# Two chained MLPs after an mLSTM cell: rounding work of the second MLP at other tiles, output copies and one product at other places

## The chip, the cores and the metric

The kernel runs on one core of a Trainium2 chip. The metric is device time in microseconds (us) of one execution. Before the change the median of three runs was 444.09 us (443.49 to 444.42).

The core has a matrix engine, TensorE (PE; its weight loads are listed as PEld), and three engines for elementwise work: VectorE (DVE), ScalarE (ACT) and GpSimd (POOL). SyncE (SP) issues DMAs here. Each engine works through its own list of instructions in order; semaphores tie the lists together.

## The reference

```python
# mLSTM cell, batch 2, 8 heads, 768 steps, head dim 40
for t in range(S):
    ...                               # gates; C, n: state and normalizer
    y[:, :, t] = o * h_tilde / max(|n q|, 1)
x = y.transpose(0, 2, 1, 3).reshape(1536, 320)
x = ((x @ w_a) * (x @ w_b)) @ w_out          # first MLP,  d_ff 1536
h = x @ w_in                                 # second MLP, d_ff 2048
out = maximum(0.01 * h, h) @ w_out2
```

All is float32 in and out. The kernel splits each operand of its MLP products into a rounded high part and a low part (what the rounding left), and adds the products of the parts.

## The kernel before, in words

**First MLP.** The attention part makes x in six chunks of 256 tokens. The first MLP runs over 48 tiles (`Tile(n)`, n below `TILES1`): four groups of columns (1, 1, 2 and 2 chunks, `SPANS1`), each over 12 blocks of 128 hidden features. The last group is tiles 36 to 47, of 512 tokens. For each tile PE does `project_in(t)` (16 matmuls, halves a and b, L1299) and then `project_out(t - 2)` (8 matmuls). Between them ACT copies half a (`copy_product`, L798), DVE multiplies (`gate`, L1051), ACT rounds the product (`hidden_high`, L804) and DVE takes the remainder (`hidden_low`, L1057). The two halves live in PSUM banks, so the a half of the next tile needs the copy of this one, and the b half needs its `hidden_low`. When a group is done (`Tile.last`), ACT's `copy_x1` and DVE's `add_x1` bring its output to SBUF as x1, and `project_out` of the next group's first tile waits for its banks.

**Second MLP.** It multiplies in a Strassen-like way with seven products for a pair of hidden blocks and two chunks of tokens. There are three groups of tokens (`N2`) and eight pairs (`NPAIR`), 24 steps in all: step n works on group n // 8 and pair n % 8. Each step has products 1, 6, 5, 2, 3, 7, 4 (four matmuls each, L1349), with sums of them on DVE (L1078 M1+M6, L1084 C12, L1091 second sum, L1097 C21, L1102 C22), copies of products 1 and 5 on ACT (L819, L825), the leaky ReLU and rounding on ACT (`hidden_high2` L834, `gate2` L840), the low part on DVE (`hidden_low2` L1108), and the output products (`project_out`, L1396, four token blocks of three matmuls) of the two hidden blocks of the step before. Product 4 reads what `second_sum` wrote to its bank's neighbour; product 7 adds to the bank that M1+M6 has read; product 3 writes to the bank that `copy_m5` has read.

**Operands of the second MLP.** Each pair of W (`("w", p)`) and each group of x1 (`("x", g)`) is loaded raw by SP (`load_w2(p)`, `load_ops(g)`, nine DMAs), gets four sums on POOL (`sums`, L628), and is then split: the left-over rows by `round_rest` on ACT (L809; for W also its output rows, L812) and `low_rest` on DVE (L1064, and L1069 for the output rows), the whole by `finish` on POOL (L634, L636). The raw W pairs lie over the weights of the first MLP, so `load_w2(p)` waits until the output of a certain tile has been computed:

```python
sp.wait_ge(p2_done, TILES1 - NT1 + min((p * PAIRW - 1) // W1C + 1, NT1))
```

For p = 1 this is the output of tile 37, for p = 2 and 3 those of tiles 39 and 41. `load_ops(1)` needs the x1 of the third group, which is copied in tile 37's turn.

In the tiles of `SHARED_AT` ACT and DVE do the left-over rows; the other pairs (4 to 7) and x group 2 are done wholly on POOL, by `prepare` (L643, L646), pair by pair with their output rows in `prepare_out` (L656, L658). `MADE` is the order in which the operands are made; all semaphores count by it. The order of the work is written out by hand: each engine has its loop over the tiles and then over the steps.

**Output.** The results of a group are copied from PSUM to `y_out` by ACT (token blocks 0 and 1, L856) and DVE (2 and 3, L1124) and stored by SP.

Of the kernel before, what the change touches and what calls it, by code (L numbers as in the profile page):

```python
# [6 lines left out]
F32 = mybir.dt.float32  # L7
# [40 lines left out]
N2 = NCH // 2  # L48
NI = 4
# [14 lines left out]
NPAIR = NT2 // 2  # L64
# [11 lines left out]

SHARED_AT = {36: ("w", 0), 37: ("x", 0), 39: ("x", 1), 41: ("w", 1), 43: ("w", 2), 45: ("w", 3)}
SHARED = 4
MADE = [*SHARED_AT.values(), *(("w", p) for p in range(SHARED, NPAIR)), ("x", N2 - 1)]

# [44 lines left out]
def build(nc, gates0_d, gates_row_d, gates_ch_d, qk_d, tok_d, o_d, w1_d, w2_d, out_d):  # L125
# [4 lines left out]
    with ctx:  # L130
# [313 lines left out]
        def _(sp):  # L444
# [106 lines left out]
            load_w2(0)  # L551
            load_ops(0)
            load_ops(1)
            for p in range(1, NPAIR):
                load_w2(p)
# [14 lines left out]
        def _(pool):  # L570
# [120 lines left out]
            finish(("w", 0))  # L691
            sums(("x", 1))
            finish(("x", 0))
            sums(("w", 1))
            finish(("x", 1))
            sums(("w", 2))
            finish(("w", 1))
            sums(("w", 3))
            finish(("w", 2))
            finish(("w", 3))  # L700
            for p in range(SHARED, NPAIR):
                prepare(("w", p))
                prepare_out(p)
# [3 lines left out]
        def _(act):  # L707
# [98 lines left out]
            def round_rest(what):  # L806
                _, _, mixed, rest, _ = parts(what)
                act.wait_ge(summed, 4 * MADE.index(what) + 4)
                act.activation(mixed, rest, ACT.Identity).then_inc(rest_rounded, 1)  # L809
                kind, p = what  # L810
                if kind == "w":
                    act.activation(w2_out(p, 0, 0, False, 2), w2_out(p, 1, 0, True, 2),  # L812
                                   ACT.Identity).then_inc(out_rounded, 1)
# [77 lines left out]
            for n in range(N2 * NPAIR):  # L891
                if n:
                    hidden_high2(2 * n - 1)
                copy_m1(n)
                if n:
                    gate2(2 * n - 1)
                copy_m5(n)
                if n == 1:
                    copy_x1(Tile(TILES1 - 1))
                elif n > 1 and n % NPAIR == 1:  # L900
                    copy_outputs(n // NPAIR - 1)
                hidden_high2(2 * n)
                gate2(2 * n)
            hidden_high2(2 * N2 * NPAIR - 1)
            gate2(2 * N2 * NPAIR - 1)
# [3 lines left out]
        def _(dve):  # L909
# [143 lines left out]
            def hidden_low(t):  # L1053
                dve.wait_ge(high_done, t.n + 1)
                if t.n >= 3:
                    dve.wait_ge(p2_done, t.n - 2)
                nc.vector.tensor_tensor(hl[:, t.n % 3, 0:t.size], banks[:, t.bank, 0:t.size],  # L1057
                                        hh[:, t.n % 3, 0:t.size].bitcast(F32), ALU.subtract).then_inc(low_done, 1)

            def low_rest(what):  # L1060
                _, _, mixed, rest, _ = parts(what)
                rows = low_rows(what)
                dve.wait_ge(rest_rounded, MADE.index(what) + 1)
                nc.vector.tensor_tensor(mixed[rows], rest[rows], mixed[rows].bitcast(F32),  # L1064
                                        ALU.subtract).then_inc(rest_split, 1)
                kind, p = what
                if kind == "w":
                    dve.wait_ge(out_rounded, p + 1)
                    nc.vector.tensor_tensor(w2_out(p, 1, 0, False, 2), w2_out(p, 1, 0, True, 2),  # L1069
                                            w2_out(p, 0, 0, False, 2).bitcast(F32), ALU.subtract).then_inc(out_split, 1)  # L1070
# [75 lines left out]
            for t in [Tile(n) for n in range(TILES1)]:  # L1146
                gate(t)
                hidden_low(t)
                if t.n in SHARED_AT:
                    low_rest(SHARED_AT[t.n])  # L1150
# [3 lines left out]
                attention(2 * t.n + 1)  # L1154
            for n in range(N2 * NPAIR):
                first_sum(n)
                if n:
                    hidden_low2(2 * n - 1)
                if n > 1 and n % NPAIR == 1:
                    copy_outputs(n // NPAIR - 1)  # L1160
                sum_c12(n)
                second_sum(n)
                if n == 1:
                    add_x1(Tile(TILES1 - 1))
                hidden_low2(2 * n)
                sum_c21(n)
                sum_c22(n)
            hidden_low2(2 * N2 * NPAIR - 1)
            copy_outputs(N2 - 1)

        @block.tensor
        def _(pe):
# [256 lines left out]
            for n in range(N2 * NPAIR):  # L1429
                before = [Tile(TILES1 + 2 * n + x) for x in (-2, -1)]  # L1430

                for m in (1, 6, 5, 2):
                    product(m, n)
                if n:
                    project_out(before[0], range(0, 1))
                else:
                    project_out(before[0])
                product(3, n)
                product(7, n)
                if n:  # L1440
                    project_out(before[0], range(1, NI))
                    project_out(before[1], range(0, 2))
                else:
                    project_out(before[1])
                product(4, n)
                if n:
                    project_out(before[1], range(2, NI))
            for n in range(TILES - 2, TILES):
# [53 lines left out]
```

## Time and profile before

| what | value |
|---|---|
| runs, median (lowest, highest) | 444.09 us (443.49, 444.42) |
| the profiled execution, its own time | 443.21 us |
| span of its records | 441.4 us |
| mean granted TensorE clock | 0.992 of full |
| PE busy | 424.9 us, 96% |
| DVE, ACT, POOL busy | 224.5, 194.0, 177.1 us |

The span runs from the first to the last instruction; the rest of the execution's time lies outside it. Busy shares are of the span. A row of the timeline gives start, duration, engine, line of the kernel, operation and operands, and in brackets how long the engine had been idle and what ended that.

### The profile page before, as it was taken

How to read it: one execution, taken by the hardware profiler on the slowest of the kernel's cores; microseconds unless marked ns; L12 is line 12 of the kernel's file. 1: busy time of each engine (PE TensorE's matmuls, PEld its weight loads, DVE VectorE, ACT ScalarE, POOL GpSimd, SP SyncE). 2: the span in 40 equal slices, each digit the busy share in tenths (PEclk: the TensorE clock that was granted, in tenths of full speed). 3: DMA queues.
4: the chain of work that ended last, by engine and by line, in shares of the span. 5: the costliest groups of instructions: out<-in, count | busy, mean ns of one | idle time of the engine just before them, and what ended most of it. 6: DMA issues, size and time to landing. Idle time of an engine off the chain costs nothing.

```text
span 441.4 us, 8341 instructions
## 1 busy us (share of the span) xinstructions
PE 424.9 (96%) x3231; PEld 387.9 (88%) x3231; DVE 224.5 (51%) x425; ACT 194.0 (44%) x407; POOL 177.1 (40%) x141
## 2 busy tenths in 40 slices
PE   8899999999999999998759999999999999999997
PEld 6799999999878888886548888999999999999996
DVE  5644848565355354455164443554445544454543
ACT  5669473633633522235113333543444434444442
POOL 0898932230230120064596589999019400000000
PEclk9999999999999999999969999999999999999999
DMA  6999235352061010131302243100031000010001
GB/s 186 388 328 385 78 87 217 87 237 70 11 242 39 30 33 2 51 124 59 113 0 79 77 142 120 50 1 2 1 95 61 0 2 1 1 60 1 1 1 61
DMA packets 14249, 38.90 MB, mean 88 GB/s; under 512 B 1770, under 2 KB 3754, under 8 KB 12930
## 3 DMA queue, kind: packets, MB, share of 16 engines
q1 hardware_dynamic: 13598, 37.21, 24.5%
q10 hardware_dynamic: 612, 1.16, 1.0%
q8 instruction: 26, 0.43, 0.4%
q14 instruction: 13, 0.11, 0.1%
HBM read 33.13 MB, written 2.05 MB: 80 GB/s over the span
## 4 chain that ended last, share of the span: by engine, by line
PE 84%; issue 3%; POOL 3%; SPq 3%; DVE 3%; DMA 2%; ACT 2%; ACTq 0%; DVEq 0%; POOLq 0%
PE banks L1316 26%; PE banks L1396 19%; PE banks L1349 18%; PE banks L1376 13%; PE banks L1186 3%; POOL x_raw L628 3%; PE banks L1223 2%; SPq L474 2%; DMA qk_buf<-qk 1%; PE banks L1212 1%; PE banks L1232 1%; DMA x_raw<-x 1%; PE banks L1198 1%; ACT x_parts L809 1%; PE banks L1242 1%
## 5 line engine op out<-in xcount | busy, mean ns | idle before, releaser
L1316 PE MATMUL banks<-x_parts,w_slots 128*128 128x256 f32 (+1 forms) x768 | 145.4, 343 | 7.5 <-DVE hidden_low L1057 3.7
L1316 PEld LDWEIGHTS banks<-x_parts,w_slots 128*128 128x128 f32 x768 | 121.0, 192 | 24.9 <-DVE hidden_low L1057 4.5
L1349 PE MATMUL banks<-x_parts,w_parts 128*128 128x256 f32 x672 | 92.4, 283 | 0.2 <-ACT m_copy L819 0.2
L1349 PEld LDWEIGHTS banks<-x_parts,w_parts 128*128 128x128 f32 x672 | 87.6, 191 | 0.7 <-ACT m_copy L819 0.4
L1396 PE MATMUL banks<-w_parts,hidden_high 128*128 128x320 f32 x348 | 79.0, 310 | 1.2 <-ACT y_out L856 0.9
L834 ACT ACTIVATE hidden_high<-banks 128x512 fp32r<-128x512 f32 x48 | 28.7, 598 | 90.2 <-DVE banks L1102 52.4
L1376 PE MATMUL banks<-hidden_high,w_slots 128*128 128x256 f32 (+1 forms) x240 | 64.9, 344 | 1.3 <-DVE x L1113 1.3
L1051 DVE TENSOR_TENSOR banks<-banks,a_copy 128x256 f32<-128x256 f32 (+1 forms) x48 | 27.1, 564 | 74.8 <-PE banks L1316 67.6
L1396 PEld LDWEIGHTS banks<-w_parts,hidden_high 128*128 128x128 f32 x348 | 56.9, 189 | 1.8 <-DVE hidden_low L1108 1.3
L1396 PE MATMUL banks<-w_parts,hidden_low 128*128 128x320 f32 x180 | 55.6, 309 | 0.0
L804 ACT ACTIVATE hidden_high<-banks 128x256 fp32r<-128x256 f32 (+1 forms) x48 | 23.5, 490 | 72.4 <-DVE banks L1051 69.2
L1376 PE MATMUL banks<-hidden_low,w_slots 128*128 128x256 f32 (+1 forms) x144 | 47.4, 336 | 0.0
L1376 PEld LDWEIGHTS banks<-hidden_high,w_slots 128*128 128x128 f32 x240 | 41.2, 190 | 6.8 <-DVE x L1113 1.7
L798 ACT ACTIVATE a_copy<-banks 128x256 f32<-128x256 f32 (+1 forms) x48 | 23.4, 487 | 48.8 <-PE banks L1316 48.8
L582 POOL TENSOR_SCALAR_AFFINE_SELECT weights<-weights 128x512 f32<-128x512 f32 x20 | 12.7, 635 | 78.3 <-ACT weights L713 78.3
L1108 DVE TENSOR_TENSOR hidden_low<-banks,hidden_high 128x512 fp32r<-128x512 f32 x48 | 33.2, 692 | 20.3 <-ACT banks L840 20.2
L628 POOL TENSOR_TENSOR w_raw<-w_raw 128x256 f32<-128x256 f32 x32 | 25.3, 791 | 41.6 <-DMA w_raw<-w 39.7
L1057 DVE TENSOR_TENSOR hidden_low<-banks,hidden_high 128x256 fp32r<-128x256 f32 (+1 forms) x48 | 26.8, 558 | 28.8 <-ACT hidden_high L804 26.6
L1396 PEld LDWEIGHTS banks<-w_parts,hidden_low 128*128 128x128 f32 x180 | 33.8, 188 | 0.0
L606 POOL TENSOR_TENSOR w_slots<-w_raw,w_slots 128x1088 fp32r<-128x1088 f32 x12 | 30.1, 2531 | 1.0 <-ACT w_slots L746 0.9
L1376 PEld LDWEIGHTS banks<-hidden_low,w_slots 128*128 128x128 f32 x144 | 27.3, 189 | 2.9
L628 POOL TENSOR_TENSOR x_raw<-x_raw 128x512 f32<-128x512 f32 x12 | 16.7, 1394 | 32.3 <-DMA x_raw<-x 31.6
(133 smaller groups left out, 494.4 us busy)
## 6 DMA issues: line engine op xcount, KB each, us to landing
w_raw<-w SPq DMA_DIRECT2D x12, 576.0 KB, 6.8
qk_buf<-qk SPq DMA_DIRECT2D x5, 1024.0 KB, 9.2
weights<-a_scratch SPq DMA_DIRECT2D x5, 1024.0 KB, 7.5
w_raw<-w SPq DMA_DIRECT2D x8, 512.0 KB, 3.8
w_raw<-w SPq DMA_DIRECT2D x7, 320.0 KB, 4.2
tok_buf<-tok SPq DMA_DIRECT2D x5, 336.0 KB, 3.3
tok_buf<-tok SPq DMA_DIRECT2D x5, 320.0 KB, 5.2
o_gate<-og SPq DMA_DIRECT2D x5, 320.0 KB, 2.9
```

Of the source, the lines that this page charges most:

```text
L606: nc.gpsimd.tensor_tensor(w1_part(j, 1, 0, W1L), w1_raw(j, W1L), w1_part(j, 0, 0, W1L).bitcast(F32), ALU.subtract).then_inc(w_ready, 1)
L628: nc.gpsimd.tensor_tensor(a, b, c, op).then_inc(summed, 1)
L798: act.activation(acp[:, 0:t.size], banks[:, 0, 0:t.size], ACT.Identity).then_inc(copy_done, 1)
L804: act.activation(hh[:, t.n % 3, 0:t.size], banks[:, t.bank, 0:t.size], ACT.Identity).then_inc(high_done, 1)
L834: act.activation(hh[:, k % 3], banks[:, h_bank(k), :], ACT.Prelu, alpha=SLOPE).then_inc(high2_done, 1)
L1051: nc.vector.tensor_tensor(h, h, a, ALU.mult).then_inc(gate_done, 1)
L1057: nc.vector.tensor_tensor(hl[:, t.n % 3, 0:t.size], banks[:, t.bank, 0:t.size], hh[:, t.n % 3, 0:t.size].bitcast(F32), ALU.subtract).then_ ...
L1108: nc.vector.tensor_tensor(hl[:, k % 3], banks[:, h_bank(k), :], hh[:, k % 3].bitcast(F32), ALU.subtract).then_inc(low2_done, 1)
L1316: ins = nc.tensor.matmul(banks[:, bank, 0:t.size], w, xs[:, xi, t.cols], start=(n == 0), stop=(n == len(terms) - 1))
L1349: ins = nc.tensor.matmul(banks[:, bank, 0:CT], operand(pair_r[p], P, pa, a), operand(ops_r[g % 2], CT, pb, b), start=(first and k == 0), s ...
L1376: ins = nc.tensor.matmul(out_tile(t, kc), lhs, rhs[:, 0:t.size], start=(clears and n == 0), stop=(t.last and n == len(pairs) - 1), skip_gr ...
L1396: ins = nc.tensor.matmul(banks[:, OUT[i], 0:DM], h[:, i * P:(i + 1) * P], w[part], start=(t.j == 0 and n == 0), stop=(t.last and n == 2))
```

## The change

Six edits, all of order and place; what is computed stays.

1. `SHARED_AT`: the left-over rows of x group 0 are done at tile 38 instead of 37; of x group 1 at tile 43 instead of 39, with DVE's part in two halves, the second at tile 44; of W pair 2 at tile 45 instead of 43 and of pair 3 at 46 instead of 45. Pairs 0 and 1 stay at 36 and 41. `MADE` follows.
2. SP: `load_w2(1)` ahead of `load_ops(1)`.
3. POOL: another order of `sums` and `finish`; for pairs 4 to 7 the left-over rows leave POOL (`prepare` becomes `sums` and `finish`). ACT and DVE do them after their other work of steps 1 to 4 of the second MLP (`SHARED_AT_PAIR`). The output rows of these pairs stay on POOL.
4. ACT: step 1 does copy_m1, hidden_high2, copy_m5, gate2; `copy_x1` of the last tile moves from step 1 to the end of step 0; `copy_outputs` from step 9 (17) to the end of step 8 (16). 
5. DVE: `copy_outputs` goes ahead of `first_sum` of step 9 (17), `add_x1` ahead of `hidden_low2` in step 1.
6. PE: step 0 does products 3 and 7 right after 2, then the output of tile 46, product 4, the output of tile 47. In the last step product 4 comes three token blocks earlier.

```diff
-SHARED_AT = {36: ("w", 0), 37: ("x", 0), 39: ("x", 1), 41: ("w", 1), 43: ("w", 2), 45: ("w", 3)}
+SHARED_AT = {36: ("w", 0), 38: ("x", 0), 41: ("w", 1), 43: ("x", 1), 45: ("w", 2), 46: ("w", 3)}
+SECOND_HALF_AT = {44: ("x", 1)}
+SHARED_AT_PAIR = {1: ("w", 4), 2: ("w", 5), 3: ("w", 6), 4: ("w", 7)}
...
             load_ops(0)
+            load_w2(1)
             load_ops(1)
-            for p in range(1, NPAIR):
+            for p in range(2, NPAIR):
...
             finish(("w", 0))
-            sums(("x", 1))
             finish(("x", 0))
             sums(("w", 1))
-            finish(("x", 1))
+            sums(("x", 1))
             sums(("w", 2))
             finish(("w", 1))
             sums(("w", 3))
+            finish(("x", 1))
             finish(("w", 2))
+            sums(("w", 4))
             finish(("w", 3))
+            sums(("w", 5))
             for p in range(SHARED, NPAIR):
-                prepare(("w", p))
+                if p + 2 < NPAIR:
+                    sums(("w", p + 2))
+                finish(("w", p))
                 prepare_out(p)
...
-                if kind == "w":
+                if kind == "w" and p < SHARED:        # in round_rest and in low_rest
...
             for n in range(N2 * NPAIR):               # ACT
-                if n:
+                if n == 1:
+                    copy_m1(n)
                     hidden_high2(2 * n - 1)
-                copy_m1(n)
-                if n:
+                    copy_m5(n)
                     gate2(2 * n - 1)
-                copy_m5(n)
-                if n == 1:
-                    copy_x1(Tile(TILES1 - 1))
-                elif n > 1 and n % NPAIR == 1:
-                    copy_outputs(n // NPAIR - 1)
+                else:
+                    ...                               # as before
                 hidden_high2(2 * n)
                 gate2(2 * n)
+                if n == 0:
+                    copy_x1(Tile(TILES1 - 1))
+                elif n % NPAIR == 0:
+                    copy_outputs(n // NPAIR - 1)
+                if n in SHARED_AT_PAIR:
+                    round_rest(SHARED_AT_PAIR[n])
...
+            def first_half(what):                     # DVE
+                _, _, mixed, rest, _ = parts(what)
+                rows, cols = low_rows(what), slice(0, BW // 2)
+                dve.wait_ge(rest_rounded, MADE.index(what) + 1)
+                nc.vector.tensor_tensor(mixed[rows, cols], rest[rows, cols], mixed[rows, cols].bitcast(F32),
+                                        ALU.subtract)
+            def second_half(what):
+                ...                                   # columns BW // 2 to BW, then rest_split + 1
...
             for n in range(N2 * NPAIR):               # DVE
+                if n > 1 and n % NPAIR == 1:
+                    copy_outputs(n // NPAIR - 1)
                 first_sum(n)
+                if n == 1:
+                    add_x1(Tile(TILES1 - 1))
                 if n:
                     hidden_low2(2 * n - 1)
-                if n > 1 and n % NPAIR == 1:
-                    copy_outputs(n // NPAIR - 1)
                 sum_c12(n)
                 second_sum(n)
-                if n == 1:
-                    add_x1(Tile(TILES1 - 1))
                 hidden_low2(2 * n)
                 sum_c21(n)
                 sum_c22(n)
+                if n in SHARED_AT_PAIR:
+                    low_rest(SHARED_AT_PAIR[n])
...
                 for m in (1, 6, 5, 2):                # PE
                     product(m, n)
+                if n == 0:
+                    product(3, n)
+                    product(7, n)
+                    project_out(before[0])
+                    product(4, n)
+                    project_out(before[1])
+                elif n < N2 * NPAIR - 1:
+                    ...                               # as before
+                else:
+                    project_out(before[0], range(0, 1))
+                    product(3, n)
+                    product(7, n)
+                    project_out(before[0], range(1, NI - 1))
+                    product(4, n)
+                    project_out(before[0], range(NI - 1, NI))
+                    project_out(before[1])
```

## Rows read from the trace of the kernel before

**Rows 1.** The page: busy time and share; the chain that ended last, by engine
```profile
PE 424.9 (96%) x3231; PEld 387.9 (88%) x3231; DVE 224.5 (51%) x425; ACT 194.0 (44%) x407; POOL 177.1 (40%) x141
PE 84%; issue 3%; POOL 3%; SPq 3%; DVE 3%; DMA 2%; ACT 2%; ACTq 0%; DVEq 0%; POOLq 0%
```

**Rows 2.** By stretches: start:end, length, busy (instructions) by engine, granted clock, DMA
```profile
189.03:199.91 10.88, 10.88 (x50) 9.01 (x48) 5.67 (x7) 3.86 (x6) 8.74 (x8) 1.00 0.27 75
199.91:212.39 12.48, 11.20 (x50) 8.93 (x48) 6.59 (x7) 5.66 (x8) 3.70 (x3) 1.00 0.24 74
212.39:234.09 21.70, 14.39 (x50) 10.84 (x48) 8.63 (x6) 4.09 (x6) 19.58 (x12) 0.84 0.15 45
217.95:221.56 3.61, 0.04 (x1) 0.03 (x1) 0.59 (x1) 2.18 (x2) 3.53 (x3) 1.00 0.00 0
221.56:225.10 3.54, 3.54 (x8) 2.35 (x8) 3.54 (x1) 0.00 (x0) 3.54 (x2) 0.52 0.00 0
225.10:228.95 3.85, 0.11 (x1) 0.00 (x1) 3.10 (x3) 1.08 (x2) 3.69 (x3) 0.94 0.00 0
273.92:281.93 8.01, 7.53 (x54) 7.07 (x55) 4.78 (x10) 4.45 (x10) 7.43 (x8) 1.00 0.38 133
281.93:330.09 48.16, 48.16 (x367) 48.16 (x366) 23.67 (x49) 20.98 (x43) 26.50 (x26) 1.00 0.08 23
330.09:337.61 7.52, 7.10 (x55) 6.93 (x54) 4.18 (x9) 3.66 (x9) 7.11 (x6) 1.00 0.25 89
385.77:393.38 7.61, 7.11 (x55) 6.93 (x54) 4.18 (x9) 3.74 (x9) 0.00 (x0) 1.00 0.25 87
```

**Rows 3.** Timeline, tiles 38 to 41: start, us, engine, line, operands, idle before
```profile
202.35 3.22 DVE L1064 TENSOR_TENSOR x_parts<-x_raw,x_parts 32x1792 fp32r<-32x1792 f32 x1 [1.93 <-ACT x_parts L809]
205.60 0.68 DVE L1113 TENSOR_TENSOR x<-banks,x_rest 64x512 f32<-64x512 f32 x1
206.37 0.67 SPq L470 DMA_DIRECT2D x_raw<-x  x1
213.87 5.34 POOL L628 TENSOR_TENSOR x_raw<-x_raw 128x512 f32<-128x512 f32 x4 [10.18 <-DMA x_raw<-x]
219.24 1.70 ACT L809 ACTIVATE x_parts<-x_raw 128x1792 fp32r<-128x1792 f32 x1 [7.06 <-POOL x_raw L628]
220.94 3.99 POOL L636 TENSOR_TENSOR x_parts<-x_raw,x_parts 128x1792 fp32r<-128x1792 f32 x1
220.97 5.84 DVE L1064 TENSOR_TENSOR x_parts<-x_raw,x_parts 32x1792 fp32r<-32x1792 f32 x1 [8.07 <-ACT x_parts L809]
```

**Rows 4.** Timeline, DVE in the turns of tiles 36 and 41
```profile
192.93 0.70 DVE L1051 TENSOR_TENSOR banks<-banks,a_copy 128x512 f32<-128x512 f32 x1 [3.38 <-PE banks L1316]
195.13 1.08 DVE L1064 TENSOR_TENSOR w_parts<-w_raw,w_parts 32x896 fp32r<-32x896 f32 x1
...
234.74 1.82 DVE L1064 TENSOR_TENSOR w_parts<-w_raw,w_parts 32x896 fp32r<-32x896 f32 x1
236.59 0.83 DVE L1069 TENSOR_TENSOR w_parts<-w_raw,w_parts 128x640 fp32r<-128x640 f32 x1
```

**Rows 5.** Timeline: one pair of W from its DMA to its sums
```profile
245.16 0.38 SPq L458 DMA_DIRECT2D w_raw<-w  x1
249.95 3.18 POOL L628 TENSOR_TENSOR w_raw<-w_raw 128x256 f32<-128x256 f32 x4 [4.71 <-DMA w_raw<-w]
```

**Rows 6.** Timeline: step 0, and the end of step 2
```profile
268.36 0.39 ACT L825 ACTIVATE m_copy<-banks 128x256 f32<-128x256 f32 x1 [0.58 <-PE banks L1349]
...
288.31 0.42 DVE L1102 TENSOR_TENSOR banks<-banks,m_copy 128x256 f32<-128x256 f32 x1
289.60 2.12 POOL L646 TENSOR_TENSOR w_parts<-w_raw,w_parts 32x896 fp32r<-32x896 f32 x1
```

**Rows 7.** The chain that ended last, step 9: start, length, what
```profile
331.85 0.44 ACT y_out L856
```

**Rows 8.** Timeline, the last output tile
```profile
436.60 0.56 PE L1396 MATMUL banks<-last_out,hidden_high 128*128 128x320 f32 x2 [0.18 <-DVE hidden_low L1108]
```

## The prediction before the run

> **What bounds the kernel now.** I read the page first [rows 1]: TensorE (PE) is busy for 96% of a 441.4 us span and holds 84% of the chain that ended last. So only its waits, and stretches at a lower granted clock, can be given back. The table by stretches [rows 2] then shows where those are. Two undisturbed tiles of the last group of the first MLP take 10.88 us, 5.44 each. Tiles 38 and 39 (199.91 to 212.39) take 12.48, and tiles 40 and 41 (212.39 to 234.09) take 21.70, instead of 10.88 each pair. In the second MLP seven steps from 281.93 take 48.16, 6.88 each; step 1 takes 8.01, step 9 takes 7.52, step 17 takes 7.61. These excesses are the fund: 1.60 + 10.82 = 12.42 us in the first MLP, 1.13 + 0.64 + 0.73 = 2.50 in the second, and a small wait at the end.
>
> The timeline says why [rows 3]. Tile 38: in tile 37's turn VectorE (DVE) did the left-over rows of x part 0 (L1064, 202.35 to 205.57) and only then add_x1 (L1113, to 206.28), for which PE's output bank waited. Tiles 40 and 41: the operand transfers of x part 1 were issued from 206.37 and GpSimd (POOL) began its sums at 213.87 when they had landed, ending at 219.21. ScalarE (ACT), in order, stood in round_rest of tile 39 until then (219.24, 7.06 idle), then DVE took 5.84 us for its left-over rows. Behind both lay the copy and the gate of tile 40. Of the 10.82 us, 3.61 + 3.85 are the two gaps [rows 2]. In the eight matmuls between the gaps the granted clock is 0.52: they run at the 1.2 GHz level, after a stretch in which PE was busy for 0.04 us, and take 3.54. The rest, 10.82 - 7.46 = 3.36, is what this clock cost in them and in the eight after the second gap.
>
> **The change, part by part.** I carry the period forward: tile n starts at 189.03 + 5.44 (n - 36). Within a tile, from rows of tile 36 [rows 4]: gate at +3.90, low part at +5.26 to +5.95.
>
> *Tile 38.* x part 0 is rounded a tile later, so copy_x1 and add_x1 follow the low part of tile 37 directly (about 199.7 to 202.2), ahead of the need near 204.9. Saves 1.60. The left-over rows then run from about 206.9 to 208.9 (2 us for twice the columns of the W form's 1.08, POOL being idle) [rows 4] and tile 39's gate is due at 209.25. Fits, by 0.3. If this cover failed it would cost the overrun only.
>
> *Tiles 40 and 41.* x part 1 goes from tile 39 to 43. Its nine DMAs are queued behind load_w2(1) on SP, which waits for output tile 37: 210.9. They are issued from 211.9 and by the 7.5 us of [rows 3] (206.37 to 213.87) have landed near 219.5; W1's sums come before, since the DMA-to-sums time of a W operand is 4.79 us (245.16 to 249.95) [rows 5]: 215.8 to 218.9, against their rounding in tile 41, due at 221.5, 2.6 us spare. The sums of x part 1 (5.34, up to 6.7 beside DVE) end by 227, and their rounding is due at 232.4: 5.3 us spare. So the gap of ACT goes whole: 10.82 saved, the low clock with it, since that is seen only beside the long gaps. Total in the first MLP 12.42.
>
> *What comes late next.* How DVE and POOL meet in SBUF stands in [rows 3]: POOL's L636 of x runs from 220.94 to 224.93, and the DVE L1064 issued at 220.97 ends 1.88 after it. That is about its own working time, so DVE's instruction of two SBUF operands stood still until POOL's ended. The W form is 1.08 alone and 1.82 where it met one [rows 4]. New order of POOL: w3's sums start at 237.5 (its DMA is released by output tile 41, at 232.7, plus 4.79) and take 3.18 + about 1.0 for the DVE half of x part 1 put between them; then finish of x part 1: L634 1.68 (241.7 to 243.4) and L636 about 4.0 (243.5 to 247.5). In tile 45 W2's left-over rows come to DVE at 244.2, stand until 247.5, run to 248.5, then its output rows 0.83 more [rows 4]: 249.3. Tile 46's gate was due at 247.3, so it is 2.0 late. Then 0.70 gate, 0.60 ACT, 0.69 low part with small gaps: its low part ends at about 251.4, and the second half of tile 47's project_in, which needs its bank at 250.7, waits 0.8. Tile 47 is late on DVE too (W3's rows, at 251.7, meet POOL's L636 until 252.3), but what depends on it, the copies of products 1 and 5 in step 0, comes just in time. Bounds: 0, if POOL's L636 comes after DVE's instruction; 1.5, if they start together (3.99 - 3.3 more). I take 0.8, by the row of 5.84.
>
> The Trainium skill, page "SBUF — State Buffer", section "SBUF: two separate sides", calls this shared pair "an exclusive lock, not a bandwidth split". By a proportional sharing the 0.8 would shrink to nothing, and the result would be 428.1 on the profiled execution's scale. The trace agrees with the lock: the instruction ends at 226.81, 1.88 after POOL's.
>
> *Steps 0 and 1 of the second MLP.* In step 0 products 3 and 7 now follow 2 at once. Product 3 wants m5's copy: in the trace of before this was done 1.86 us after the start of the step (266.89 to 268.75) [rows 6], and product 3 is due after 16 matmuls at 1.92: no wait, 0.1 at most, or 0.5 if the lateness of tile 47 shows here. Step 0 keeps its matmuls. In step 1 copy_x1 and add_x1 are off the way of copy_m5 and of C12 and copy_m1 goes ahead of hidden_high2: M1+M6 (0.42) and add_x1 (0.68) end 2.4 into the step, the low part at 3.6, C12 and M4's operand (0.43 each) by 4.5, needed at 5.5, 1.0 us spare. Saves 1.13 (bounds 0.6 and 1.13).
>
> *Left-over rows of pairs 4 to 7 in steps 1 to 4.* ACT gets 0.94 in its gap after gate2, before the next hidden_high2, with 1.5 us free: nothing. DVE gets 1.0 to 3.2 (alone, or behind a POOL instruction of 2.12) after C22, which ends as the next step starts (288.73 for 288.81) [rows 6]. The next deadline is M1+M6, wanted 2.84 into the step and 0.42 long: 2.3 us free. By the new order POOL idles in step 1, is in sums of 0.79 each in step 2, and in the output rows (1.56 at most) in steps 3 and 4, so DVE ends by +1.8: nothing. POOL is rid of the same work, 2.12 and a rounding for each of four pairs. Its last pair would be ready at about 293, for a step that starts near 303. Bounds: nothing (these steps have no wait that could go) and 0.8 a step.
>
> *Output copies.* ACT's two copies move from behind copy_m5 in step 9 to the end of step 8, where their data is ready at +5.1 and +5.5; DVE's two (0.49 each) move ahead of M1+M6 of step 9 and end at about +1.0. In before PE waited for ACT's at 331.85 [rows 7]. Saves 0.64 and 0.73 (bounds: half of it, all of it).
>
> *Last step.* Product 4 goes three output tiles earlier (1.3 us), with m4 at +4.7; C22 then waits for DVE's low part, and the last low part ends at about +8.1 where PE needs it at +8.6. PE's wait of about 0.17 before 436.60 goes [rows 8]; PE is then bound by its own work.
>
> **Sum**, on the profiled execution (443.21, of which the span is 441.4): 443.21 - 12.42 + 0.8 - 1.13 - 1.37 - 0.17 = 428.9. It stood 0.88 below the median of the runs; 444.09 - 14.3 = 429.8.
>
> **Rivals.**
> 1. *The DVE/POOL meetings cost more.* For it: three pairs of low_rest now lie in tiles 41 to 46 beside a POOL that hardly rests. Against: tile 36 had the same meeting and no loss. If tile 41, 45 and 46 each delay PE by 1 or so, plus 0.5 in step 0: 2 to 4 us instead of 0.8, 431 to 433.
> 2. *The second MLP pays*: M7 waits for M1+M6 behind the left-over rows, 0.7 in each of four steps, 2.8: 432.6. For it: DVE can stand 2.1 us behind an instruction of POOL; against: the slack of 2.3.
> 3. *Only part goes*: a short wait of ACT for W1's sums in tile 41, spare 2.6 us. With transfers 2 us slower beside the nine small ones and POOL still in x part 0's finish (to 214.7): 1 to 3 us, 431 to 433.
> 4. *Slower.* x part 1's transfer or sums are not ready in tile 43. ACT, the gate and PE stand as before. It costs from 5.3 us of lateness on, each us one, plus 3.4 for the low clock: it takes over 16 us of lateness to lose all 14.3, and then 445. Against it: the transfer took 7.5 us when queued alone. That would need SP to be held.
>
> **How the numbers follow.** Forecast 0.62 (own range 428.4 to 431), rival 1 0.2, rival 2 0.08, rival 3 0.07, rival 4 0.03. The range 428.2 to 433.0 leaves out rival 4, the far ends of the others, and a gain larger than the whole fund. All but the fourth are faster by far more than 0.2%, about what a measurement of this kernel can tell from no change: 0.96 faster, 0.01 same, 0.03 slower.
>
> **What would show it.** Right: tiles 38 to 41 at 5.44 us each, the granted clock at 1.00 through the middle, ACT's idle before x part 1's rounding gone, steps 1, 9 and 17 at 6.9; the one wait left a DVE L1064 of W2 of over 3 us in tile 45 and PE idle of under a us in tile 47. Wrong: a gap over 2 us in tiles 41 to 47, or steps 2 to 5 longer than 6.9. The forecast fails as a whole if transfers of x part 1 start much later than 212.

## The result, and the profile after

The changed kernel took 427.95 us (median of 4 runs, 427.64 to 428.36) against 444.25 for the kernel before (443.49 to 444.46). The ratio is 0.9637, with a 95% interval of 0.962 to 0.9653: 16.3 us faster. The forecast was 429.8 with a range of 428.2 to 433.0, so the sign and most of the size were right, and the time lies 0.25 us below the range: the forecast missed about 2 us of gain. Of the four executions one (428.36) lies inside the range. Measured again with another group of executions of before, the changed kernel took 428.10 for 443.96, 15.9 us less, so some tenths of the 16.3 are chance; this median, too, lies just below the range.

In the table by stretches of the changed kernel (columns as in [rows 2]) the rows are tiles 36 to 46, tile 47, step 0, step 1, steps 2 to 8, step 9, step 17, and the last step to PE's end:

```profile
189.05:248.89 59.84, 59.84 (x265) 49.57 (x265) 31.25 (x32) 21.73 (x32) 43.76 (x33) 1.00 0.28 88
248.89:254.69 5.80, 5.74 (x26) 4.42 (x26) 4.85 (x5) 2.62 (x5) 5.56 (x5) 1.00 0.45 150
254.69:261.97 7.28, 7.28 (x47) 6.41 (x46) 3.35 (x7) 3.48 (x7) 6.88 (x8) 1.00 0.15 32
261.97:268.93 6.96, 6.96 (x54) 6.92 (x54) 3.99 (x9) 4.50 (x10) 3.48 (x5) 1.00 0.59 211
268.93:317.09 48.16, 48.16 (x366) 48.16 (x366) 28.76 (x54) 24.45 (x48) 27.14 (x23) 1.00 0.08 23
317.09:323.97 6.88, 6.88 (x54) 6.88 (x54) 4.08 (x9) 3.00 (x7) 6.56 (x5) 1.00 0.28 98
372.13:379.01 6.88, 6.88 (x54) 6.88 (x54) 4.08 (x9) 3.00 (x7) 0.00 (x0) 1.00 0.27 95
413.41:423.81 10.40, 10.39 (x76) 10.12 (x75) 4.39 (x9) 5.01 (x10) 0.00 (x0) 1.00 0.01 2
```

Eleven tiles take 59.84, exactly 5.44 each, where the stretches of [rows 2] had 12.48 and 21.70 for two tiles; the granted clock is 1.00 in every row. Steps 9 and 17 are at 6.88, and steps 2 to 5, which now carry DVE's left-over rows, are as long as before (48.16 for seven). DVE and ACT are 5.1 and 3.5 us busier in them, and PE does not notice.

The meetings of DVE and POOL came where the working had put them. DVE and POOL around tile 45, in the timeline of the changed kernel:

```profile
241.07 1.71 POOL L638 TENSOR_SCALAR x_parts<-x_raw 128x1792 fp32r<-128x1792 f32 x1
242.86 4.07 POOL L640 TENSOR_TENSOR x_parts<-x_raw,x_parts 128x1792 fp32r<-128x1792 f32 x1
243.94 3.93 DVE L1094 TENSOR_TENSOR w_parts<-w_raw,w_parts 32x896 fp32r<-32x896 f32 x1
247.91 0.83 DVE L1099 TENSOR_TENSOR w_parts<-w_raw,w_parts 128x640 fp32r<-128x640 f32 x1
248.65 0.69 DVE L1068 TENSOR_TENSOR banks<-banks,a_copy 128x512 f32<-128x512 f32 x1
250.01 0.69 DVE L1074 TENSOR_TENSOR hidden_low<-banks,hidden_high 128x512 fp32r<-128x512 f32 x1 [0.66 <-ACT hidden_high L812]
```

W pair 2's left-over rows started at 243.94 (expected 244.2) and ended at 247.87, 0.94 after POOL's 4.07 us. The low part of tile 46 ended at 250.70 (expected 251.4), which is the very moment PE's next matmul was due (248.89 + 1.81). That was still late for the weight load, which had been idle for 0.48 us:

```profile
250.75 1.68 PEld L1352 LDWEIGHTS banks<-x_parts,w_slots 128*128 128x128 f32 x8 [0.48 <-DVE hidden_low L1074]
```

So the one wait that the forecast kept, 0.8, cost 0.36: tile 47 took 5.80 (248.89 to 254.69), and in before an undisturbed 5.44, by its chain:

```profile
261.45 3.63 PE banks L1316 x16
265.08 1.81 PE banks L1376 x8
```

### The profile page after: what moved, and what is told of

Read it like the earlier page. It is cut to its first block, busy times and chain, and to the rows that moved or that the text cites. A ratio compares the mean times of both kernels' runs of the same rounds, so it can differ in the third digit from the quotient of the medians.

```text
span 426.6 us, 8342 instructions
## 1 busy us (share of the span) xinstructions
PE 419.7 (98%) x3231; PEld 385.6 (90%) x3231; DVE 229.9 (54%) x430; ACT 198.1 (46%) x411; POOL 169.1 (40%) x133
## 4 chain that ended last, share of the span: by engine, by line
PE 94%; DVE 2%; DMA 2%; ACT 1%; issue 1%; ACTq 0%; POOL 0%; DVEq 0%; POOLq 0%
PE banks L1352 30%; PE banks L1432 20%; PE banks L1385 19%; PE banks L1412 15%; PE banks L1222 3%; PE banks L1259 2%; DMA qk_buf<-qk 2%; PE banks L1248 1%; PE banks L1268 1%; PE banks L1234 1%; PE banks L1278 1%; DVE w_parts L1094 1%; ACTq L439 0%; DVE banks L1068 0%; ACT y_transposed L739 0%
## 5 line engine op out<-in xcount | busy, mean ns | idle before, releaser
L1352 PE MATMUL banks<-x_parts,w_slots 128*128 128x256 f32 (+1 forms) x768 | 142.3, 338 | 0.2
L1352 PEld LDWEIGHTS banks<-x_parts,w_slots 128*128 128x128 f32 x768 | 119.1, 190 | 16.2 <-DVE hidden_low L1074 0.5
L632 POOL TENSOR_TENSOR w_raw<-w_raw 128x256 f32<-128x256 f32 x32 | 26.4, 826 | 40.4 <-DMA w_raw<-w 38.5
L848 ACT ACTIVATE banks<-banks 128x512 f32<-128x512 f32 x48 | 28.2, 587 | 0.8
```

The lines of the kernel that those rows point to most:

```text
L632: nc.gpsimd.tensor_tensor(a, b, c, op).then_inc(summed, 1)
L848: act.activation(h, h, ACT.Prelu, alpha=SLOPE).then_inc(gate2_done, 1)
L1352: ins = nc.tensor.matmul(banks[:, bank, 0:t.size], w, xs[:, xi, t.cols], start=(n == 0), stop=(n == len(terms) - 1))
```

## Experiments: where do the missing 2 us come from?

By the two profiles alone the working fits: the profiled executions are 443.21 and 428.36, 14.85 apart, for a sum of 14.3. The difference between the medians is 16.3. Theory A: the profiled execution of before was a lucky one, and in most others the stall costs more. Theory B: the extra lies outside the span or in the second MLP.

**The kernel before again.** No edit.

> The kernel before, unchanged, profiled again and timed. The profiled execution of before took 443.21 us, the other three 443.5 to 444.5, while of the changed kernel the profiled one was the slowest of four. Theory A (the missing 1.5 us of the gain lies in executions of before that lose more in the middle than the profiled one did): span minus the 441.4 of before varies with the granted clock, executions near 444.4 have a span near 442.6 and a mean clock below 0.992. Theory B (it lies outside the span): spans stay near 441.4 while times vary, or the clock is the same.

Measured: 443.83 us, ratio 0.9989 (0.9976 to 1.0002). All executions of the kernel before in this group, sorted by their mean granted clock:

```
mean clock   executions   median us   span below the time by
0.992             6        443.5        1.75
0.988            17        444.2        1.77
0.984-0.985      12        444.2        1.75
```

What lies outside the span is the same everywhere, so theory B's first half falls. Six executions of 35 kept the clock of the profiled one; the rest had a lower one, and their medians are 0.7 us higher. Between the two lower rows the median doesn't change, so the mean clock orders the times only in part. The new profile was one of the others (445.2 us, clock 0.984). Its stretches from the end of tile 40's project_in on:

```profile
218.90:222.52 3.62, 0.04 (x1) 0.03 (x1) 0.60 (x1) 2.18 (x2) 3.54 (x3) 0.85 0.00 0
222.52:226.20 3.68, 3.68 (x8) 2.48 (x8) 3.68 (x1) 0.00 (x0) 3.68 (x2) 0.50 0.00 0
226.20:229.91 3.71, 0.08 (x2) 0.01 (x1) 2.96 (x3) 1.08 (x2) 3.55 (x3) 0.50 0.00 0
229.91:233.40 3.49, 3.49 (x8) 2.81 (x9) 0.00 (x0) 0.00 (x0) 3.33 (x4) 0.50 0.00 0
233.40:236.50 3.10, 3.10 (x11) 2.45 (x10) 1.89 (x3) 1.97 (x3) 3.10 (x1) 0.73 0.00 0
```

The gaps have the length of [rows 2] (3.62 for 3.61, 3.71 for 3.85), but the clock fell inside the first one, stayed at 0.50, the 1.2 GHz level, through the eight matmuls and the second gap, and came back only in the output of tile 39. From the start of tile 36 to that of the second MLP this execution took 79.13 us (189.61 to 268.74), the profiled one 77.70 (189.03 to 266.73). Of the 1.43 between them, 1.02 lie behind the second gap (229.91 to 236.07, 6.16 for 5.14), where the clock came back later, and 0.40 at tile 38, whose wait was longer (7.40 for 7.00).

**PE kept busy in the gaps.** In the kernel before, ahead of the waits of tile 41's halves:

```diff
+                    if t.n == 41:
+                        for _ in range(22 if a else 14):
+                            nc.tensor.matmul(banks[:, 5, 0:t.size], w1_part(t.j, 0, AB), xs[:, 0, t.cols],
+                                             start=True, stop=True)
```

> The kernel before with 14 and 22 extra matmuls of no use (into a free bank) in the two gaps ahead of the halves of tile 41, so that PE is busy there and the granted clock should stay at the 2.4 GHz level. The prediction put 3.36 us on the clock, in both halves. If that is so: 440.9 (444.25 - 3.36). The chain of before holds the low clock only in the second half (the first is covered by DVE's 5.84 us): 1.7 us less, 442.6. Theory A adds that the executions then agree better with each other.

Measured: 441.58 us (441.23 to 441.87), ratio 0.9938 (0.992 to 0.9955), that is 2.45 less than the 444.03 of before in the group (2.0 to 3.6 by the interval); clock 0.999 or 1.00 in all six executions. They agree within 0.64 us, the 23 of before in the same group within 3.6. The chain of waits of this kernel through tile 41:

```profile
220.66 0.04 DVE x_parts L1064
220.70 0.46 issue
221.16 0.02 DVEq L1056
221.18 5.42 issue
226.60 0.71 DVE banks L1051
227.31 0.02 issue
227.33 0.61 ACT hidden_high L804
227.94 0.02 issue
227.96 0.70 DVE hidden_low L1057
228.66 0.04 issue
228.71 2.11 PE banks L1320 x8
```

The same eight matmuls in the chain of before:

```profile
228.95 3.48 PE banks L1316 x8
```

Only the second half of the project_in is on the chain, and takes 2.11 where it took 3.48, 1.4 less; the first half lies under DVE's instruction of 5.9 us (from 220.66). So the 3.36 that the prediction gave to the clock counted the covered half too. The price in a typical execution, 2.45, is still more than the chain's 1.4 (1.7 in the expectation, which set undisturbed matmuls against the 3.48); in the execution profiled again the low clock cost another 1.0. Theory A is shown in its direction: the stall and the clock behind it cost more in most executions, and vary more, than one profile said. In size it covers about 0.8 of what is missing, by which the median of before lies above its profiled execution; the rest is accounted for further down. Nor is the clock all that varies: in x0_at_37 and late_x1, below, it stays at 0.999 or 1.00 in every execution, and they differ by 1.9 and 2.8 us.

**Each half of the change alone.** `only_first` is the changed kernel with the loops of the second MLP's steps (PE, ACT, DVE) as they were in before, but with the left-over rows kept at the end of steps 1 to 4; `only_second` is the kernel before with the new loops and without the left-over rows. Core of it:

```diff
 # only_second, PE (ACT and DVE in the same way)
-                if n:
-                    project_out(before[0], range(0, 1))
-                else:
-                    project_out(before[0])
+                if n == 0:
+                    product(3, n)
+                    product(7, n)
+                    project_out(before[0])
...
```

> The changed kernel with the orders of the second MLP's steps put back (PE's steps 0 and 23, ACT's and DVE's places of the copies in steps 0, 1, 8, 9, 16, 17); the new tiles of the roundings, the SP and POOL orders and the left-over rows in steps 1 to 4 stay. By the two traces the first MLP gave 12.2 us: 432.0 by that alone. If the 1.5 us that is missing lies in the first MLP (theory A): 430.5. If it lies in the second: 432.0.

> The kernel before with only the orders of the second MLP's steps changed (steps 0, 1, 8, 9, 16, 17, 23). By the traces: 0.80 for steps 0 and 1, 0.64, 0.73, and 0.46 at the end, together 2.6: 441.6. The prediction's own terms were 2.67. If the missing 1.5 us lies here: 440.1.

Measured: only_first 430.56 (430.11 to 430.77), ratio 0.9688 (0.9667 to 0.9709): 13.5 less than before (12.9 to 14.8 by the interval). only_second 441.49, ratio 0.9944 (0.9926 to 0.9963): 2.5 less (1.6 to 3.3). They add up to 16.0, so nothing between the halves can be seen, and theory B's second half falls: the missing gain lies in the first MLP, 13.5 where the prediction had 12.4 - 0.8 = 11.6.

**The two moves of the first MLP put back one at a time**, in the changed kernel:

```diff
 # x0_at_37
-SHARED_AT = {36: ("w", 0), 38: ("x", 0), ...
+SHARED_AT = {36: ("w", 0), 37: ("x", 0), ...
 # x1_at_39: also load_ops(1) ahead of load_w2(1), sums(("x", 1)) ahead of finish(("x", 0)),
 #           finish(("x", 1)) ahead of sums(("w", 2))
-SHARED_AT = {36: ("w", 0), 38: ("x", 0), 41: ("w", 1), 43: ("x", 1), 45: ("w", 2), 46: ("w", 3)}
-SECOND_HALF_AT = {44: ("x", 1)}
+SHARED_AT = {36: ("w", 0), 38: ("x", 0), 39: ("x", 1), 41: ("w", 1), 45: ("w", 2), 46: ("w", 3)}
+SECOND_HALF_AT = {}
```

> The changed kernel with the left-over rows of x part 0 back at tile 37, ahead of copy_x1 and add_x1. Prediction's term: 1.6 us more, 429.6. By the profiles of before run again this wait measured 1.5 to 2.0, since it follows the time at which nine DMAs are issued: 429.5 to 430.0. Rival: the earlier work of POOL (finish of x part 0 two microseconds earlier) takes the meeting out of tile 45 and the loss is smaller, 429.0.

> The changed kernel with the roundings of x part 1 back at tile 39 (its operand DMAs ahead of load_w2(1) again, POOL's sums of it before the finish of x part 0); all else stays changed. Theory: the stall and the low clock behind it come back whole. The profiled run of before lost 10.8 us there, but by the repeated runs a typical execution keeps the low clock longer: 427.95 + 12.3 = 440.3, and the mean clock differs from run to run between 0.984 and 0.992. Rival (the prediction's own size): 438.8, all runs near 0.992.

Measured: x0_at_37 429.70 (ratio 0.9684, 0.9642 to 0.9726), 1.75 more than the changed kernel: as expected. x1_at_39 435.94 (ratio 0.9819, 0.9783 to 0.9855), only 8.0 more; both theories had expected over 10. The timeline of x1_at_39 shows what neither had thought of:

```profile
200.69 0.68 DVE L1142 TENSOR_TENSOR x<-banks,x_rest 64x512 f32<-64x512 f32 x1 [0.91 <-ACT x_rest L856]
201.45 0.67 SPq L473 DMA_DIRECT2D x_raw<-x  x1
208.90 5.40 POOL L631 TENSOR_TENSOR x_raw<-x_raw 128x512 f32<-128x512 f32 x4 [5.48 <-DMA x_raw<-x]
214.33 1.70 ACT L816 ACTIVATE x_parts<-x_raw 128x1792 fp32r<-128x1792 f32 x1 [4.40 <-POOL x_raw L631]
216.06 5.87 DVE L1093 TENSOR_TENSOR x_parts<-x_raw,x_parts 32x1792 fp32r<-32x1792 f32 x1 [5.41 <-ACT x_parts L816]
```

In before, add_x1 ended at 206.28 and the DMAs of x part 1 followed at 206.37 [rows 3]. With x part 0's rows a tile later, add_x1 starts at 200.69, the DMAs at 201.45, and ACT's wait in tile 39 is 4.40 instead of 7.06. The wait of 1.6 us at tile 38 had been feeding the large one behind it. That is a third theory, C: the two moves overlap, each taking part of the same stall. It was tested by the first move alone, in the kernel before:

```diff
-SHARED_AT = {36: ("w", 0), 37: ("x", 0), 39: ("x", 1), ...
+SHARED_AT = {36: ("w", 0), 38: ("x", 0), 39: ("x", 1), ...
```

> The kernel before with one number changed: the left-over rows of x part 0 at tile 38 instead of 37. The prediction gave this move 1.60 us: 442.4. Theory of the interaction: add_x1 of the third group ends 5 us earlier (201.4 instead of 206.3), the DMAs of x part 1 are issued 5 us earlier, and the gap of tiles 40 and 41 shrinks with them. Put back singly, the two moves cost 1.75 and 8.0, together (first MLP) 13.5: 443.96 - 1.75 - 3.7 = 438.5, the DMAs of x part 1 issued near 201.5, and the clock 0.992 or more in most executions.

Measured: 439.38 (438.85 to 441.38), ratio 0.9904 (0.9867 to 0.9941): 4.8 less than the 444.18 of before (2.6 to 5.9 by the interval), three times the 1.60 of the prediction. Its rows:

```profile
200.91 0.69 DVE L1113 TENSOR_TENSOR x<-banks,x_rest 64x512 f32<-64x512 f32 x1 [0.91 <-ACT x_rest L849]
201.67 0.67 SPq L470 DMA_DIRECT2D x_raw<-x  x1
209.13 5.41 POOL L628 TENSOR_TENSOR x_raw<-x_raw 128x512 f32<-128x512 f32 x4 [5.45 <-DMA x_raw<-x]
216.90 2.09 PE L1316 MATMUL banks<-x_parts,w_slots 128*128 128x512 f32 x8 [1.20 <-ACT a_copy L798]
224.31 3.78 PE L1316 MATMUL banks<-x_parts,w_slots 128*128 128x512 f32 x8 [5.33 <-DVE hidden_low L1057]
```

The first gap of PE is now 1.20 instead of 3.58, and the eight matmuls behind it run in 2.09, at a granted clock of 1.00; the second gap, set by DVE's 5.87 us, is still followed by eight at the low clock (3.78). Theory C holds: 4.8 for the first move, 8.0 for the second on top of it. That is 12.8 of the 13.5; the last 0.7 is about what medians of four runs leave open, and was not followed up. Taken the other way round the moves are worth about 11.6 and 1.75: x0_at_37, with x part 1 moved and x part 0 not, is 14.2 below the 443.88 of before in its group, of which 2.5 belong to the second MLP. Alone the two would sum to some 16.4, and together they give 13.5.

**How much slack x part 1 has.** The changed kernel with another large load ahead of its operands:

```diff
             load_w2(1)
+            load_w2(2)
             load_ops(1)
-            for p in range(2, NPAIR):
+            for p in range(3, NPAIR):
```

> The changed kernel with load_w2(2) also ahead of load_ops(1): the operands of x part 1 are issued from 222.8 instead of 211.8, 10.9 us later. The prediction gave 5.3 us of slack and then one us for each us of lateness: 427.95 + 5.6 = 433.6, and 3.4 more if the clock falls. By the slack of the tile behind it (ACT's copy has 2.8 us, the low part 1.3): the sums end at 236, rounding is 3.8 late, PE waits 1.3 to 2.5 and the clock stays: 429.3 to 430.5.

Measured: 431.46 (430.57 to 433.37), ratio 0.9717 (0.9677 to 0.9757): 3.5 more, between the two. The timeline of it: the DMAs from 222.24, POOL's sums only at 231.45, and ACT

```profile
236.87 1.70 ACT L818 ACTIVATE x_parts<-x_raw 128x1792 fp32r<-128x1792 f32 x1 [5.14 <-POOL x_raw L633]
```

5.1 us late. PE lost 1.65 and 0.92 at the halves of tile 45, and tile 46 started at 246.01, where two undisturbed tiles after the start of tile 44 (231.94) would have put it at 242.82: 3.2 later. So of 5.1 us of lateness 2 were swallowed by the tile's own slack, the clock stayed at 1.00, and rival 4 would have cost less per us than was written. The changed kernel itself had 4.8 us to spare: POOL's sums of x part 1 ended at 227.25, ACT took them at 232.09.

**The left-over rows of pairs 4 to 7 back on POOL**, in the changed kernel:

```diff
-                finish(("w", p))
+                rest_on_pool(("w", p))                # tensor_scalar and tensor_tensor of prepare
+                finish(("w", p))
...
-                if n in SHARED_AT_PAIR:
-                    round_rest(SHARED_AT_PAIR[n])     # and low_rest on DVE
```

> The changed kernel with the left-over rows of pairs 4 to 7 on POOL again (rounding and subtraction before each finish), nothing of them on ACT and DVE. The prediction costed this edit at nothing: 427.9, the same within 0.2%. Rival 2 had it cost up to 0.8 in each of four steps; then this kernel is 424.8 to 427. Rival the other way: the later first MLP-to-second passage makes POOL late with pair 7 and a step waits, over 429.

Measured: 428.29 (428.23 to 428.79), ratio 0.9643 (0.9611 to 0.9675): 0.2 to 0.3 more than the two medians of the changed kernel, hardly to be told from them. Rival 2, 2.8 us lost by doing these rows on ACT and DVE, falls. But the edit isn't idle. POOL's last instruction on the weights of pair 7, in this kernel and, below it, in the changed one:

```profile
300.85 2.14 POOL L640 TENSOR_TENSOR w_parts<-w_raw,w_parts 128x896 fp32r<-128x896 f32 x1
```

```profile
293.04 2.13 POOL L640 TENSOR_TENSOR w_parts<-w_raw,w_parts 128x896 fp32r<-128x896 f32 x1
```

Pair 7 is ready at 302.99 there. That is 0.2 ahead of its step's first matmul (303.17 on the chain), but the weight load ahead of it starts only at 303.04, right behind POOL, and the step takes 7.00 instead of 6.88; in the changed kernel the pair is ready at 295.17 for a step at 303.33. With the first MLP 12 us shorter, POOL stood next in line to bound the kernel, and this edit moved it 8 us away.

**The small terms.** Four kernels side by side:

> The changed kernel again, as the yardstick of this group: 427.9, within 0.4 from execution to execution, clock 1.00 in all.

> The changed kernel with POOL's subtraction of x part 1 (L640, 4.07 us) cut into two instructions of half the columns. Theory (DVE's L1094 of W pair 2 stands until the POOL instruction in progress ends, then runs 1.0): it takes 1.9 to 3.0 instead of 3.93, since it may go between the halves, and POOL's second half ends later by what DVE takes. PE: the wait in tile 47, now 0.1 or less, goes; 427.8, no more than 0.2 to gain. Rival (DVE and POOL share in proportion): L1094 takes the same 3.9.

> The changed kernel with the last step's product 4 at its old place. The prediction counted 0.17 (PE's idle before its last output tile); the chain of both traces says 10.86 against 10.40 from the start of the last step to the end of PE: 0.46 more, 428.4.

> halved_finish, and in PE's step 0 the order of before (the outputs of tile 46 between products 2 and 3, those of tile 47 before product 4), with the new places of ACT's and DVE's copies. Step 0 took 7.03 us in before and 7.28 in the changed kernel, where product 3 waits for the copy of product 5; step 1 took 8.01 and 6.96. If the gain of steps 0 and 1 comes from ACT's and DVE's places alone: step 0 at 7.0 and step 1 at 6.9 to 7.0, 427.5. If PE's order is part of it (C22 of step 0 then comes late for hidden_high2 and the low part of step 1): step 1 over 7.3 and 427.9 or more.

```diff
 # halved_finish (POOL, finish)
+                if what == ("x", 1):
+                    for k in range(2):
+                        cols = slice(k * BW // 2, (k + 1) * BW // 2)
+                        ins = nc.gpsimd.tensor_tensor(low[:, cols], whole[:, cols], high[:, cols].bitcast(F32), ALU.subtract)
 # old_last_step (PE)
-                elif n < N2 * NPAIR - 1:
+                elif n < N2 * NPAIR:
 # both_small (PE, step 0, on top of halved_finish): 1 6 5 2, tile 46, 3 7, tile 47, 4
```

| kernel | us (lowest, highest) | ratio to before |
|---|---|---|
| after_again | 428.10 (427.73, 428.25) | 0.9639 |
| halved_finish | 427.79 (427.74, 427.87) | 0.9635 |
| old_last_step | 428.74 (428.34, 432.88) | 0.967 |
| both_small | 427.72 (427.37, 428.15) | 0.9633 |

The lock: in halved_finish POOL's two halves and DVE's row are

```profile
242.38 5.06 POOL L643 TENSOR_TENSOR x_parts<-x_raw,x_parts 128x896 fp32r<-128x896 f32 x2
243.42 2.04 DVE L1100 TENSOR_TENSOR w_parts<-w_raw,w_parts 32x896 fp32r<-32x896 f32 x1
245.49 2.63 DVE L1105 TENSOR_TENSOR w_parts<-w_raw,w_parts 128x640 fp32r<-128x640 f32 x1
```

DVE's L1094 (here L1100) went between the halves and took 2.04 instead of 3.93, and POOL's pair took 5.06 instead of 4.07, longer by what DVE used. But the output rows behind it then stood for the second half, 2.63 instead of 0.83, and the gate was hardly earlier. That is taking turns by whole instructions; a proportional sharing would have left DVE's time as it was. For the kernel's time it is worth 0.3 by the medians, within what the executions differ by. Tile 47 took 5.71 here and 5.50 in both_small, which has the same halves, and 5.81 to 5.93 in the profiles of after, after_again, only_first, old_last_step and pairs_on_pool; undisturbed it takes 5.44.

The last step: old_last_step runs 10.86 from its start (412.93) to PE's end (423.79) and the changed kernel 10.40: 0.46 by the chain, and 0.6 by the medians. In its chain PE's last output tile waits for the low part:

```profile
419.76 0.61 ACT hidden_high L842
420.39 0.59 ACT banks L848
421.01 0.70 DVE hidden_low L1138
421.71 0.04 issue
421.75 2.04 PE banks L1432 x12
```

Step 0: with the outputs of tile 46 back between products 2 and 3 it takes 7.03 (253.87 to 260.90) instead of 7.28, and step 1 takes 7.02 instead of 6.96. So the gain of steps 0 and 1 comes from ACT's and DVE's places; PE's new order costs 0.2 of it, because in the changed kernel product 3 waits for the copy of product 5. ACT's and PEld's rows of the changed kernel there:

```profile
256.16 0.38 ACT L833 ACTIVATE m_copy<-banks 128x256 f32<-128x256 f32 x1 [0.58 <-PE banks L1385]
256.60 1.01 PEld L1385 LDWEIGHTS banks<-x_parts,w_parts 128*128 128x128 f32 x8 [0.20 <-ACT m_copy L833]
```

The fastest kernel of the study is both_small, 0.4 below after_again and 0.1 below halved_finish, which these runs can't tell from nothing.

## Why the prediction was right in sign and short in size

Point by point, by the prediction's own terms:

| term | predicted | measured | from |
|---|---|---|---|
| tile 38 (x part 0) | 1.60 | 4.8 alone, in before; 1.75 put back in after | x0_at_38_only, x0_at_37 |
| tiles 40, 41 (x part 1) | 10.82 | 8.0 once x part 0 is moved; about 11.6 alone, new wait included | x1_at_39, x0_at_37 |
| new wait at tile 47 | -0.8 | -0.36; -0.4 to -0.5 in four other profiles | profile after |
| first MLP together | 11.6 | 12.1 by the profiles, 13.5 by the medians | only_first |
| steps 0 and 1 | 1.13 | 0.80 | profile after |
| output copies | 1.37 | 1.37 | profile after |
| last step | 0.17 | 0.46 | old_last_step |
| left-over rows of pairs 4 to 7 | 0 | 0.1 by the profile, and 8 us of slack | pairs_on_pool |
| second MLP together | 2.67 | 2.6 by the profiles, 2.5 by the medians | only_second |

- *The step that failed* is the fund of the first MLP, and how it was carried to the median. The sum of 12.42 was read from one execution, which stood 0.88 below the median, and then taken off the median as it was. The 0.88 was treated as an offset that both kernels share. It was not: in the changed kernel the profiled execution stands 0.41 above its median. These two make 1.3 of the 1.85 by which the forecast missed (429.8 for 427.95); the 0.41 is partly chance, the slowest of four. The other 0.6 lies in the terms, 14.85 by the profiles for 14.3. What the runs show in place of the 12.42 is a price with a spread. From the start of tile 36 to that of the second MLP three profiled executions with the old order took 77.70, 78.25 and 79.13 us (before, only_second, before_again), and seven with the new order 65.34 to 65.77 (two of them with halved_finish). So the first MLP gives some 12 to 13.5, the prediction had read the mildest case, and only_first measured 13.5 by the medians. A term that holds a clock drop has a spread, and the range should have reached down by it; the three runs of before, 443.49 to 444.42, all lay above the profiled one's 443.21, which hinted that it was the exception. Why the clock came back when it did in one execution or another stays open.
- *Attribution between the two moves.* The terms 1.60 and 10.82 were added as if independent. They are not: the wait at tile 38 also held add_x1, and with it the DMAs of x part 1 by 5 us. The sum holds since both moves were made, and 1.60 is right for x part 0 moved last (1.75); moved alone in before it would have been badly forecast, 442.4 for a measured 439.4.
- *The clock's share.* 3.36 was put on the low clock in both halves of tile 41. The first half was covered by DVE; the clock cost 1.4 on the chain of the profiled executions and 2.45 in a typical one (warm_gaps). As the whole 10.82 was taken off in any case, this split did not move the sum.
- *The new wait* was placed at the right instruction and tile, 3.93 us for an expected 4.3, and was 0.4 too dear: DVE's two instructions and POOL's sums began some 0.3 us earlier than worked out, and the low part came at 250.70, just when the next matmul was due. Of the 0.36 that was left, 0.30 lies in the eight matmuls behind the wait (2.11 on the chain for 1.81), whose first weight load could not run ahead. (The expectation of only_first gives the first MLP 12.2, by 5.60 for tile 47 in before; that set the start of a matmul's row against a start on the chain, 0.16 apart.) Rivals 1 and 3 fall; W pair 1's sums ended at 218.71, 2.5 us ahead of ACT at 221.21.
- *Steps 0 and 1* lost 0.25 of the expected gain at product 3 in step 0, and 0.08 in step 1 (6.96 for 6.88). m5's copy ended at 256.54, 1.85 us after the start of the step, as in before. What the working left out is that the wait also holds back product 3's first weight load, which otherwise runs under the matmul ahead; the row of the weight loads above shows it. The forecast had none of it.
- *The last step.* The same oversight: PE's wait was read from the matmul row [rows 8], 0.18 idle, while the weight load at the same time had been idle for 0.45. The chain's work (10.86 against 10.40) gives 0.46. The row of the weight load in before:

```profile
436.60 0.30 PEld L1396 LDWEIGHTS banks<-last_out,hidden_high 128*128 128x128 f32 x2 [0.45 <-DVE hidden_low L1108]
```

## What to carry to other kernels

When a change removes a stall behind which the granted clock drops, take the stall's price from several executions, or at least give the range the width of the clock's return; one profile can be the mildest case. Before adding the terms of two stalls in a row, ask what the first one releases late: here a wait of 1.6 us on one queue set the start of the transfers behind a wait of 7. And after removing the large stall, look at which engine is just in time next. Here it was GpSimd, which without the third edit would have had pair 7 ready just as its step began. For short waits of PE read the weight loads' row, not only the matmuls'.

## What the runs showed of the hardware

The low clock outlasted its cause by a varying amount. With gaps of the same length (3.6 and 3.7 us), it was back 3.0 us after the start of the second half of tile 41 in one execution (232.0, before) and 5.1 after it in another (235.0, before_again), and in 35 executions of one kernel the mean clock took the values 0.992 (6), 0.988 (17) and 0.984 to 0.985 (12). A gap of 1.2 us was followed by matmuls at full clock (x0_at_38_only, 2.09 us for eight), and so were gaps of 1.65 and 0.92 (late_x1). Behind the gap of 5.3 us in x0_at_38_only the eight matmuls ran at 0.50 and took 3.78. When PE did matmuls of no use in the gaps of 3.6 and 3.7, the stall stayed and the time still fell by 2.45 us.

A VectorE instruction with two operands in SBUF and a GpSimd instruction took turns: 3.93 and 4.03 us (after, after_again) for an instruction of 1.08 when it met one of 4.07, 2.04 when that one was cut in two (halved_finish). VectorE instructions with one operand in PSUM kept their 0.69 to 0.70 throughout.

A wait ahead of a TensorE matmul also held back its weight load, which otherwise ran under the matmul before. In three places the weight loads had been idle for longer than the matmuls: 0.45 us for 0.18 (last step of before), 0.48 for 0.06 (tile 47 of the changed kernel) and 0.20 for nothing (its product 3 of step 0). The stretches around them were 0.46, 0.36 and 0.25 longer than without the wait.
